# Both first W1 blocks ahead of the third pair, and a fifth PSUM bank for the down-projection

## What was changed

Two things. First, the order at the passage to pair 2: ScalarE splits W1 block FPS + 1 between the fourth and the fifth operand of pair 2, where it did so after the first unit; VectorE takes the low parts of block FPS ahead of the outputs, and those of block FPS + 1 ahead of the first unit's work. Second, the banks: from the second expert on (`routed` false) output i goes to bank 3 + i % 5, and TensorE waits twice in a unit: before output 0 for all outputs of the unit before, and before output 5 for output 0 of its own. In the first expert bank 7 still serves the routing, and its units keep four banks and their waits.

```diff
+        def out_bank(par, i, routed):
+
+            return OUT_BANK + ((2 * par + i) % 4 if routed else i % (OUTS - 1))
...
-            def down2(k, m, par, slot):
+            def down2(k, m, par, slot, routed=False):
 
                 pe.wait_ge(h_ready, 4 * k + 4)
                 pe.wait_ge(w2_ready, m + 1)
                 for i in range(OUTS):
-                    if not (isinstance(k, int) and k == 0 and i < 4):
-                        pe.wait_ge(o_free, OUTS * k + i - 3)
+                    if routed:
+                        if k or i >= 4:
+                            pe.wait_ge(o_free, OUTS * k + i - 3)
+                    elif i in (0, OUTS - 1):
+                        pe.wait_ge(o_free, OUTS * k + (i + 1) // OUTS)
                     side, cols = i // 3, slice(i % 3 * P, (i % 3 + 1) * P)
-                    split_products(ps[:, OUT_BANK + (2 * par + i) % 4, :],
+                    split_products(ps[:, out_bank(par, i, routed), :],
...
             work2(2 * FPS - 1, 1)
             split_w1_unit(FPS, 0)
-            split_x2(2, 0, X_ORDER)
+            split_x2(2, 0, X_ORDER[:4])
+            split_w1_unit(FPS + 1, 1)
+            split_x2(2, 0, X_ORDER[4:])
             work2(2 * FPS, 0)
             split_w2_unit(FPS, 0, 2 * FPS - 2)
-            split_w1_unit(FPS + 1, 1)
...
             work2(2 * FPS - 1, 1)
+            leave_w1(FPS, 0)
             add_out(2 * FPS - 2, 0, 0, E - 1, WEIGH, SOON)
             leave_x2(2, 0, X_ORDER[:2])
             add_out(2 * FPS - 2, 0, 0, E - 1, WEIGH, LATER)
             leave_x2(2, 0, X_ORDER[2:4])
-            leave_w1(FPS, 0)
             add_out(2 * FPS - 1, 1, 1, E - 1, WEIGH, SOON)
             leave_x2(2, 0, X_ORDER[4:6])
             add_out(2 * FPS - 1, 1, 1, E - 1, WEIGH, LATER)
             leave_x2(2, 0, X_ORDER[6:])
+            leave_w1(FPS + 1, 1)
             work2(2 * FPS, 0)
-            leave_w1(FPS + 1, 1)
```

More of the change, by code:

```diff
@@ L749, in _ @@
                         sum_columns(ROUTE_FIRST[k])
-                    down2(k, n, p, n % 2)
+                    down2(k, n, p, n % 2, routed=True)
                     if k in ROUTE_SECOND:
@@ L1291, in _, with add_out @@
             SOON, LATER = range(2), range(2, OUTS)
-            def add_out(k, par, pair, e, how, part=range(OUTS)):
+            def add_out(k, par, pair, e, how, part=range(OUTS), routed=False):
                 for i in part:
                     dve.wait_ge(o_ready, OUTS * k + i + 1)
-                    o, y = out_tile(OUTS * (pair % 2) + i), ps[:, OUT_BANK + (2 * par + i) % 4, :]
+                    o, y = out_tile(OUTS * (pair % 2) + i), ps[:, out_bank(par, i, routed), :]
                     weight = prob[:, OUTS * pair + i, bass.ds(e, 1)]
@@ L1379, in _ @@
                         weigh_first(p)
-                    add_out(k, p, p, 0, how, SOON)
+                    add_out(k, p, p, 0, how, SOON, routed=True)
                     if k in ROUTE_FIRST:
@@ L1386, in _ @@
                         leave_w1(n + 1, (n + 1) % 2)
-                    add_out(k, p, p, 0, how, LATER)
+                    add_out(k, p, p, 0, how, LATER, routed=True)
                     if k == 1:
```

## The computation

```python
    for e in range(E):                      # E = 8, x 2304 x 512, w1[e] 512 x 1024, w2[e] 1024 x 512
        h = np.maximum(x @ w1[e], 0.0)
        ye = h @ w2[e]
        out += P[:, e:e + 1] * ye
```

## Baseline

| | |
|---|---|
| time, median of 3 (lowest to highest) | 2134.89 us (2134.77 to 2138.89) |
| profiled execution: its time, its span | 2135.89 us, 2134.1 us |
| PE busy | 2103.1 us, 99% |
| PEld busy | 1932.3 us, 91% |
| DVE busy | 1466.5 us, 69% |
| ACT busy | 643.4 us, 30% |
| POOL busy | 470.3 us, 22% |
| the chain that ended last | PE 91%, DVE 7%, issue 1%, ACT 1% |

### Profiler output for the unedited kernel

The page is one execution under the profiler, slowest core; times in us unless marked ns, Lnnn a source line. Parts: engine busy times, 40 slices in busy tenths (PEclk is TensorE's granted clock), DMA queues, the critical chain, the costliest instruction groups (busy, mean ns, idle before and its releaser), DMA issues.

```text
span 2134.1 us, 35161 instructions
## 1 busy us (share of the span) xinstructions
PE 2103.1 (99%) x12100; PEld 1932.3 (91%) x12100; DVE 1466.5 (69%) x2620; ACT 643.4 (30%) x1439; POOL 470.3 (22%) x445
## 2 busy tenths in 40 slices
PE   9999999999999999999999999999998999999999
PEld 8889999999988889999898999989897988889888
DVE  7997454554567876666666666666667888888887
ACT  7753221222232222222222222222223333333332
POOL 6632000000121111111111111111122333333332
PEclk9999999999999999999999999999999999999999
DMA  6410100000000101110110111011013212112121
GB/s 188 129 40 1 59 30 0 29 20 10 0 10 31 41 20 39 39 39 20 39 39 20 39 39 39 20 39 39 21 40 99 79 59 77 60 60 78 59 79 59
DMA packets 69871, 97.62 MB, mean 46 GB/s; under 512 B 4544, under 2 KB 43456, under 8 KB 69824
## 3 DMA queue, kind: packets, MB, share of 16 engines
q1 hardware_dynamic: 69824, 97.03, 13.8%
HBM read 92.29 MB, written 4.72 MB: 45 GB/s over the span
## 4 chain that ended last, share of the span: by engine, by line
PE 91%; DVE 7%; issue 1%; ACT 1%; DMA 0%; DVEq 0%; SPq 0%; ACTq 0%
PE ps L617 18%; PE ps L619 18%; PE ps L618 18%; PE ps L693 11%; PE ps L695 11%; PE ps L694 11%; PE ps L540 1%; PE ps L574 1%; DVE row_max L1051 1%; DVE w_lo L1251 1%; DVE denom L1064 1%; DVE act_lo L1183 1%; PE ps L536 0%; DVE acc L1304 0%; DVE acc L1349 0%
## 5 line engine op out<-in xcount | busy, mean ns | idle before, releaser
L1306 DVE SCALAR_TENSOR_TENSOR acc<-ps,prob,acc 128x512 f32<-128x512 f32 x528 | 382.4, 746 | 128.5 <-PE ps L619 128.4
L693 PE MATMUL ps<-x,w_hi 128*128 128x384 f32 x1344 | 455.1, 339 | 13.0 <-DVE w_lo L1251 6.9
L695 PE MATMUL ps<-x,w_lo 128*128 128x384 f32 x1344 | 452.6, 337 | 0.0
L694 PE MATMUL ps<-x,w_hi 128*128 128x384 f32 x1344 | 451.9, 336 | 0.0
L617 PE MATMUL ps<-w_hi,h_hi 128*128 128x512 f32 x1152 | 448.9, 390 | 1.6 <-DVE acc L1306 1.6
L619 PE MATMUL ps<-w_hi,h_lo 128*128 128x512 f32 x1152 | 450.1, 391 | 0.0
L618 PE MATMUL ps<-w_lo,h_hi 128*128 128x512 f32 x1152 | 449.7, 390 | 0.0
L453 POOL TENSOR_TENSOR w_sum<-w_raw 128x256 f32<-128x256 f32 x64 | 47.5, 742 | 1071.6 <-DMA w_raw<-w 1071.6
L693 PEld LDWEIGHTS ps<-x,w_hi 128*128 128x128 f32 x1344 | 253.8, 189 | 26.8 <-issue 15.1
L619 PEld LDWEIGHTS ps<-w_hi,h_lo 128*128 128x128 f32 x1152 | 216.2, 188 | 45.3
L617 PEld LDWEIGHTS ps<-w_hi,h_hi 128*128 128x128 f32 x1152 | 216.3, 188 | 45.0 <-DVE acc L1306 2.3
(11 more groups left out here) (130 smaller groups left out, 3054.9 us busy)
## 6 DMA issues: line engine op xcount, KB each, us to landing
w_raw<-w SPq DMA_DIRECT2D x128, 512.0 KB, 4.3
v_t<-v_win SPq DMA_DIRECT2D x16, 384.0 KB, 4.5
k_t<-kT SPq DMA_DIRECT2D x16, 288.0 KB, 3.0
q_pad<-qT SPq DMA_DIRECT2D x32, 144.0 KB, 4.0
result<-acc SPq DMA_DIRECT2D x5, 768.0 KB, 7.0
w_raw<-w_gate SPq DMA_DIRECT2D x6, 512.0 KB, 3.6
w_raw<-w_val SPq DMA_DIRECT2D x6, 512.0 KB, 4.6
w_raw<-w_out SPq DMA_DIRECT2D x6, 512.0 KB, 5.5
```

What stands on the lines that cost most here:

```text
L693: nc.tensor.matmul(dst, hi, x_hi, start=(opens and c == 0), stop=False, skip_group_check=True)
L694: nc.tensor.matmul(dst, hi, x_lo, start=False, stop=False, skip_group_check=True)
L695: last = nc.tensor.matmul(dst, lo, x_hi, start=False, stop=(c == HALF_D - 1), skip_group_check=True)
L1306: nc.vector.scalar_tensor_tensor(out=o, in0=y, scalar=weight, in1=o, op0=ALU.mult, op1=ALU.add).then_inc(o_free, 1)
```

## Timing with the edit

Run time stayed within half a per cent, down by 0.21%.

| | before | after |
|---|---|---|
| median time (runs) | 2137.09 us (19) | 2132.45 us (19) |
| lowest to highest | 2133.02 to 2140.57 us | 2128.54 to 2134.5 us |
| profiled execution: time, span | as above | 2134.38 us, 2132.6 us |
| busy | as above | PE 2103.9, PEld 1932.7, DVE 1468.3, ACT 643.4, POOL 471.1 us |

The ratio after to before is 0.9979, with a 95% interval of 0.9972 to 0.9986: 4.5 us won, between 3.0 and 6.0. The 19 runs of before include the three shown at the front, whose median (2134.89 us) lies 2.2 us under that of all 19.

What follows compares the result with a forecast made beforehand. The prediction took TensorE to bound the kernel almost everywhere. Its terms, -6.6 us at the passage and +1.0 us at the last down-projections, summed to -5.6 us, forecasting 2129.4 us, range 2126.8 to 2132.6.

Steps and rivals of the forecast that it cites:

- the last operand 2.4 us later than before: Passage to the third pair: T3 and T4 follow the second W1 block on ScalarE; last operand ready near 1624.2, not 1621.8.
- the whole 2.2 us of low clock won back: Third pair's up-projection: the low clock behind the 6.70 us wait cost about 2.2 us, regained if the clock stays up.
- the loops would gain nothing from a fifth bank: Expert loops: matmuls follow each other with no wait on a freed output bank, so a fifth bank removes nothing.
- the two last down-projections would pay one drain of 1.0 us: End of the kernel: one drain adds 1.0 us, 0.75 for the addition plus the way there and back.
- the end of GpSimd's sums: Passage to the third pair: GpSimd done with operand sums and second W1 block near 1617.
- the new stand of 2.7 us before the second down-projection: Passage: the next unit's first output waits for all six outputs, a stand of about 2.7 us, named as a price.
- two stands of under 3 us leave the clock up: Passage: two stands of about 3 us keep the clock up, as the 2.96 us one did; 2.2 us more gained.
- 6.6 us at the passage: Passage to the third pair: second up-projection starts 4.4 us earlier, and 2.2 us more if the clock stays up.
- The forecast's own lesser case: Whole kernel: with the clock lost at the passage, the sum is -3.4 us instead of -5.6 us.

## Review

### Why the direction was right and two terms were mis-sized

**The main cause of the gain is shown.** The change made the kernel 4.5 us faster (ratio 0.9979, 0.9972 to 0.9986), because TensorE no longer waits 6.70 us for the second W1 block at the passage to the third pair, and no longer runs at a low clock behind that wait. Against this gain stand a start of the first up-projection that is 3.7 us later, 1.5 us of low clock behind another stand, and 1.3 us at the end. With the five banks alone the wait came back and the kernel took as long as before (1.0002, 0.9993 to 1.0011); with the new order alone it had the whole gain (0.998, 0.9971 to 0.9989). The fifth bank gains nothing.

**Two steps of the forecast failed.** It had the last operand 2.4 us later than before, and it was 3.7 us later; and it had the whole 2.2 us of low clock won back, of which 1.5 us were lost again behind a stand of 2.20 us. So the traces show 2.6 us won where 5.6 us were forecast. The timed runs alone do not show the forecast too large, since their interval of 3.0 to 6.0 us holds 5.6.

**That the loops would gain nothing from a fifth bank: right.** Before, TensorE was busy for all of 808 us of loop, and it is so after. TensorE already had the bank it wanted each time.

**That the two last down-projections would pay one drain of 1.0 us: right in kind, 0.9 us of wait and 1.3 us in the length of the last stage.** In VectorE's timeline after, the gap between the units is 1.79 us instead of 0.61:

```profile
2122.50 0.75 DVE L1314 SCALAR_TENSOR_TENSOR acc<-ps,prob,acc 128x512 f32<-128x512 f32 x1 [1.79 <-PE ps L623]
```

The last stage, from the first output of the third pair to the last addition, grew by 1.3 to 1.5 us in the three five-bank traces (484.72, 484.76 and 484.86 against 483.39), and by 0.04 and 0.3 in the two four-bank ones.

**That the last operand would be ready 2.4 us later: mis-sized, 3.7 us.** The chain that the forecast followed was right: GpSimd sums the second W1 block, ScalarE rounds the sums and then T3 and T4 (the fifth and the sixth operand of the third pair), VectorE takes their low parts, adds four outputs and takes the low part of the last operand. From the end of the sums to the last operand the forecast counted 7.2 us (1617 to 1624.2), and the trace has 7.2 (1619.28 to 1626.47). The step that failed is the end of GpSimd's sums: against the common event of both traces it came 1.2 us later than forecast. Two of the four additions took 1.45 us instead of 0.72, at the same time as VectorE's two subtractions on the operands took 3.12 us instead of 1.82. In the kernel before, of these additions only the third met a subtraction on an operand, and both were longer than their like (0.95 us for the subtraction, 0.72 for the addition):

```profile
1620.71 1.04 DVE L1258 TENSOR_TENSOR x<-acc,x 128x768 fp32r<-128x768 f32 x1
1620.89 1.46 POOL L458 TENSOR_TENSOR w_sum<-w_sum,w_raw 128x256 f32<-128x256 f32 x1
```

By the Trainium skill, "SBUF — State Buffer", section "SBUF: two separate sides", the two engines share one pair of ports that one instruction holds whole while the other engine waits, also where a VectorE operation has two inputs in SBUF and the GpSimd operation reads SBUF. This trace agrees as far as it goes: both engines' instructions are lengthened while they overlap, GpSimd's by 0.73 us each, and VectorE's pair by 1.3 us. No run here kept the two apart, so the cause of the lengthening is argued and not shown.

That T3 and T4 wait behind the second block was in the forecast and no error of it, but it is a loss of the change: with four banks, and T3 and T4 rounded ahead of the block, the up-projection started 2.2 us earlier than with them behind it, and the kernel took 2129.39 us (0.9964, 0.995 to 0.9977).

**That the new stand of 2.7 us before the second down-projection, though called a price, adds nothing to the sum: right.** It measured 2.76 us. The prediction let the operands decide the start. With four banks that stand was 0.4 us, the stand for the operands grew from 2.2 to 5.6 us, and the up-projection started at the same point (37.12 us against 37.04, counted from the common event). Two waits that lie in parallel are not added.

**That two stands of under 3 us leave the clock up: wrong.** The reason given was the 2.96 us stand before, behind which the clock stayed at full. After, eight matmuls behind the 2.76 us stand came about 0.43 us apart instead of 0.227, and some ten behind the 2.20 us stand 0.32 instead of 0.174. When the stands were filled with matmuls whose results nobody reads, the granted clock stayed at 1.00 and the up-projection started at the same point, and the first output of the third pair came 1.5 us earlier (53.59 us against 55.10): the first dip had been hidden like the stand before it, and the second had cost 1.5 us. That the kernel as a whole gains by it the timed runs do not resolve (0.9978 against 0.9979). By the Trainium skill, "TensorE: Matmul & The Clock Gate", section "What's actually happening", the gate that follows TensorE's activity leaves the clock at one of two levels, 1.2 or 2.4 GHz. The trace agrees: but for single matmuls where the clock changes, the up-projection's spacing is one of two values, 0.32 or 0.174 us, and a granted clock such as 0.69 is a mean over a stretch that holds both.

**The sum.** Forecast: 6.6 us at the passage less 1.0 at the end, 5.6. In the traces: 3.9 less 1.3, 2.6. The missing 2.7 us at the passage are 1.3 of the operands and 1.5 of the dip. The last 0.3 us are those of the last stage. The forecast's own lesser case, 3.4 us with the clock lost, comes nearer, but not for its reason alone: it has 2.2 us for the clock and none for the operands.

**What stays open.** The timed runs give 4.5 us (3.0 to 6.0), the pair of traces 2.6. The common event, ahead of which the two kernels do nearly the same, scattered over 4.2 us in six traces, and the 19 times after over 6 us. Two things on record bear on it. Every trace has one more stretch of low clock, at the routing of the first expert: from 610 to 630 us the mean granted clock is 0.74 in four traces, and 0.83 in the two whose common event comes earliest (1585.33 and 1586.03 us). And the mean granted clock of a whole run was 0.995 or less in 9 of the 25 timed runs of the kernel before (2135.34 to 2139.62 us) and in 4 of the 11 with the banks alone, but in none of the 44 with the new order. So the old order now and then loses more to the clock than its trace shows (0.996, as in the trace after); where in the kernel is not known, since no such run was traced. Nor was it seen whether some runs of the changed kernel go through the passage without the second dip, as the scatter would allow.

### What to carry to other kernels

When a block of work is moved ahead in one engine's queue, look at what it is moved in front of: here two small operands behind a W1 block whose sums were not ready delayed the up-projection ahead of the one that the block serves. A wait that disappears is worth its length only until the next wait in parallel takes over, and a new wait costs only what sticks out from under the one beside it; follow both to the instruction that both feed. More buffers help only where the profile shows a wait for a free one, and coarser waits cost a drain wherever two consumers of the buffers follow each other directly.

### What the runs showed of the hardware that was not expected

- Stands of TensorE of 2.20 and 2.76 us in the changed kernel were followed by the low clock, and so were stands of 3.42 and 5.62 us in the two kernels with four banks and the new order. A stand of 2.96 us in the kernel before was not, nor one of 2.08 us with the banks alone. (Ahead of the one of 2.20 us an earlier dip had ended about 9 us before work resumed.) The length of one stand did not decide it in these traces.
- After the 2.20 us stand the clock was at full for the first matmuls and fell 1.3 us later, and after the 3.42 us stand 0.5 us later; after 2.76 and 5.62 us it was low at once.
- With the stands of 2.76 and 2.20 us filled by 12 and 17 matmuls the granted clock stayed at 1.00.
- VectorE's pair of subtractions took 1.82 us alone and 3.12 us while GpSimd added in SBUF; GpSimd's additions took 0.72 us alone and 1.45 us then.
